# A third staging place for late operand steps, weight sums ahead of stores on GpSimd, and an earlier split of the next super's first pair

**Trace summary.** The page is one execution under the profiler, slowest core; times in us unless marked ns, Lnnn a source line. Parts: engine busy times, 40 slices in busy tenths (PEclk is TensorE's granted clock), DMA queues, the critical chain, the costliest instruction groups (busy, mean ns, idle before and its releaser), DMA issues.

```text
span 804.5 us, 13075 instructions
## 1 busy us (share of the span) xinstructions
PE 785.7 (98%) x5132; PEld 727.6 (90%) x5132; DVE 494.8 (62%) x709; ACT 365.2 (45%) x583; POOL 216.5 (27%) x275
## 2 busy tenths in 40 slices
PE   8999999999999999999999996999999999999998
PEld 7999999988888888888889885999999999999998
DVE  6866655564446554435542775787466886576874
ACT  4544443433334333334333664645365644466543
POOL 2430344403330323305320563302143202232000
PEclk9999999999999999999999999999999999999999
DMA  7653266434343353403546435698425697423683
GB/s 262 211 170 124 89 203 204 150 115 136 128 157 114 105 171 114 148 1 119 187 166 192 174 133 207 232 403 322 144 78 184 216 409 284 150 75 110 205 268 129
DMA packets 50956, 140.58 MB, mean 175 GB/s; under 512 B 7504, under 2 KB 15440, under 8 KB 50896
## 3 DMA queue, kind: packets, MB, share of 16 engines
q1 hardware_dynamic: 39648, 96.75, 34.7%
q0 software_dynamic: 11104, 42.74, 15.3%
q10 hardware_dynamic: 144, 0.26, 0.1%
HBM read 99.88 MB, written 35.91 MB: 169 GB/s over the span
## 4 chain that ended last, share of the span: by engine, by line
PE 86%; DVE 6%; DMA 2%; POOL 2%; ACT 1%; issue 1%; SPq 1%; DVEq 0%; ACTq 0%
PE psum L1221 8%; PE psum L1222 8%; PE psum L1223 8%; PE psum L1208 8%; PE psum L1209 7%; PE psum L1210 7%; PE psum L1353 6%; PE psum L1355 6%; PE psum L1354 6%; PE psum L1317 6%; PE psum L1319 6%; PE psum L1318 6%; PE psum L1165 1%; DMA t_lo<-o 1%; PE psum L1131 1%
## 5 line engine op out<-in xcount | busy, mean ns | idle before, releaser
L921 DVE TENSOR_TENSOR pool_words<-psum,pool_words 128x512 f32<-128x512 f32 (+1 forms) x80 | 50.6, 632 | 111.4 <-ACT pool_words L667 111.4
L1221 PE MATMUL psum<-g_hi,w_hi 128*128 128x512 f32 (+1 forms) x320 | 117.6, 367 | 0.1
L1223 PE MATMUL psum<-g_hi,w_lo 128*128 128x512 f32 (+1 forms) x320 | 117.5, 367 | 0.0
L1222 PE MATMUL psum<-g_lo,w_hi 128*128 128x512 f32 (+1 forms) x320 | 117.5, 367 | 0.0
L1208 PE MATMUL psum<-x_hi,w_hi 128*128 128x512 f32 (+1 forms) x300 | 111.9, 373 | 0.0
L1210 PE MATMUL psum<-x_hi,w_lo 128*128 128x512 f32 (+1 forms) x300 | 110.3, 368 | 0.0
L1209 PE MATMUL psum<-x_lo,w_hi 128*128 128x512 f32 (+1 forms) x300 | 110.2, 367 | 0.0
L1317 PE MATMUL psum<-w_hi 128*128 128x384 f32 x288 | 98.4, 342 | 10.7 <-ACT pool_words L777 8.6
L667 ACT ACTIVATE pool_words<-psum 128x512 f32<-128x512 f32 (+1 forms) x80 | 44.3, 553 | 134.4 <-PE psum L1210 124.4
L1319 PE MATMUL psum<-w_hi,w_lo 128*128 128x384 f32 x288 | 97.5, 339 | 0.0
L1318 PE MATMUL psum<-w_lo,w_hi 128*128 128x384 f32 x288 | 97.5, 339 | 0.0
(11 more groups left out here) (144 smaller groups left out, 1585.5 us busy)
## 6 DMA issues: line engine op xcount, KB each, us to landing
w_hi<-s_hi SPq DMA_DIRECT2D x42, 512.0 KB, 5.7
w_lo<-s_lo SPq DMA_DIRECT2D x42, 512.0 KB, 7.2
w_hi<-t_hi SPq DMA_DIRECT2D x18, 384.0 KB, 6.4
w_lo<-t_lo SPq DMA_DIRECT2D x18, 384.0 KB, 7.7
w_hi_words<-w SPq DMA_DIRECT2D x11, 512.0 KB, 3.4
w_lo_words<-w SPq DMA_DIRECT2D x11, 512.0 KB, 3.5
pool_words<-qT SPq DMA_DIRECT2D x18, 256.0 KB, 4.1
pool_words<-v SPq DMA_DIRECT2D x18, 256.0 KB, 4.8
```

The source lines that it names most:

```text
L1221: pe.matmul(ps, w_hi[:, 1, cols], g_hi[:, s, here], start=f == 0, stop=False)
L1222: pe.matmul(ps, w_hi[:, 1, cols], g_lo[:, s, here], start=False, stop=False)
L1223: mm = pe.matmul(ps, w_lo[:, 1, cols], g_hi[:, s, here], start=False, stop=f == FT - 1)
```

**Timings so far.**

| what | before |
|---|---|
| median of 3 runs | 806.36 us (805.9 to 807.44) |
| profiled execution, its own time | 806.29 us |
| span of the profiled execution | 804.5 us |
| TensorE matmul busy | 785.7 us (98%) |
| VectorE busy | 494.8 us (62%) |
| ScalarE busy | 365.2 us (45%) |
| GpSimd busy | 216.5 us (27%) |
| idle before L1317, all supers | 10.7 us, 8.6 us of it until ScalarE's L777 |

**Reference program.**

```python
def reference(q, k, v, moe_w_in, moe_w_out, moe2_w_in, moe2_w_out):
    # softmax attention inside chunks of 64; 4 batches, 8 heads, 576 positions, head size 64
    x = attention(q, k, v)                                    # 2304 tokens x 512
    h = x @ moe_w_in;  y = (h - tanh(h)) @ moe_w_out          # 512 -> 2048 -> 512
    h = y @ moe2_w_in; g = h * tanh(log1p(exp(h)))            # the gate is mish(h)
    return g @ moe2_w_out                                     # 2304 x 512
```

**Modification.** The last seven steps get a new order of staging places: 0, 2, 1, 0, 2, 0, 2 instead of 0, 1, 0, 1, 0, 0, 0. Place 2 is the part of `g_hi` and `g_lo` that unit 2 of the first super writes, so unit 2 waits for the last store from it. GpSimd takes `add_in` ahead of `store_step` in the loop over pairs, and ahead of the last store after it. The split of part 0 of the next super's first pair moves from unit 3 into the last pair, parts 1 and 2 from unit 7 to unit 3.

```diff
-STEP_PLACE = [0 if k >= EARLY_STEPS + 4 else k % 2 for k in range(len(STEPS))]
+STEP_PLACE = [k % 2 for k in range(EARLY_STEPS)] + [0, 2, 1, 0, 2, 0, 2]
...
+        o_hi.append(g_hi[:, :, :].rearrange("p a n -> p (a n)")[:, WIDE:2 * WIDE])
+        o_lo.append(g_lo[:, :, :].rearrange("p a n -> p (a n)")[:, WIDE:2 * WIDE])
...
             for s in range(SUPERS):
                 for j in range(PAIRS):
+                    if 2 <= j + 1 < PAIRS:
+                        add_in(PAIRS * s + j + 1)
                     if s == 0 and j >= 2:
                         store_step(EARLY_STEPS + j - 2)
-                    if 2 <= j + 1 < PAIRS:
-                        add_in(PAIRS * s + j + 1)
+                if s + 1 < SUPERS:
+                    add_in(PAIRS * (s + 1))
                 if s == 0:
                     store_step(EARLY_STEPS + 6)
                 if s + 1 < SUPERS:
-                    add_in(PAIRS * (s + 1))
                     add_in(PAIRS * (s + 1) + 1)
...
             def load_tokens(s, i):
-                for place in range(2):
+                for place in range(3 if s == SUPERS - 1 else 2):
...
                     elif s > 0 and j < 2:
-                        act.wait_ge(product_ready, 7 * PAIRS * s)
+                        act.wait_ge(product_ready, 7 * (PAIRS * s - 1 + j))
...
                 place = STEP_PLACE[k]
-                if k > 1:
+                if stored_before(k, place) > 0:
                     act.wait_ge(step_stored[place], stored_before(k, place))
...
+                if u == 2:
+                    act.wait_ge(step_stored[2], stored_before(len(STEPS), 2))
                 if u >= G_UNITS:
...
                     if j + 2 < PAIRS:
                         in_hi(n + 2, 0)
+                    if j == PAIRS - 1 and s + 1 < SUPERS:
+                        in_hi(n + 1, 0)
...
                     if more and at == 3:
-                        in_hi(after, 0)
+                        in_hi(after, 1)
+                        in_hi(after, 2)
...
-                    if more and at == 7:
-                        in_hi(after, 1)
-                        in_hi(after, 2)
...
                     keep_c21(n)
+                    if j == PAIRS - 1 and s + 1 < SUPERS:
+                        in_lo(n + 1, 0)
                     if s == 0 and j > 0:
                         step_lo(EARLY_STEPS + j - 1)
...
                     if more and at == 3:
-                        in_lo(after, 0)
+                        in_lo(after, 1)
+                        in_lo(after, 2)
...
-                    if more and at == 7:
-                        in_lo(after, 1)
-                        in_lo(after, 2)
```

More of the change, by code:

```diff
@@ L330, in build @@
         y_kept, y_moved = sem("y_kept"), sem("y_moved")
-        raw_loaded, step_stored = [[sem(f"{n}{r}") for r in range(2)] for n in ("raw_loaded", "step_stored")]
+        raw_loaded, step_stored = [[sem(f"{n}{r}") for r in range(3)] for n in ("raw_loaded", "step_stored")]
         weight_sums, token_sums = sem("weight_sums"), sem("token_sums")
```

**Effect.** The kernel now needs 1.8% more time.

| what | before | after |
|---|---|---|
| median | 806.13 us (805.73 to 807.44, 4 runs) | 819.84 us (818.48 to 822.45, 4 runs) |
| ratio, 95% interval | | 1.0175 (1.0155 to 1.0196) |
| span of the profiled execution | 804.5 us | 817.5 us (its own time 819.32 us) |

The kernel is slower by 13.7 us, 1.75%. The first matmul of the second super's pairs starts at 567.25 us in the trace of before and at 580.39 us after, 13.1 us later; the spans differ by 13.0 us. So the whole loss arises inside the first super.

The account below looks back on a forecast made before the run. TensorE was taken to bound the kernel nearly everywhere, except in the first super's products, where the change acts. Terms +6.7 + 3 - 1 = +8.7 us on 806.13 us gave 815 us, range 808 to 821, with slower at 0.87.

Parts of the forecast that it names:

- the wait that was named: Ahead of unit 2 in the first super: unit 2 now waits for the last step's store, after some 9 us of idle TensorE.
- The gain that was eaten: First super's pairs: the sixth late step's 6.90 us wait goes, but three pairs pay 2.3 us more each, 6.9 us.
- The clock in the pairs: Behind TensorE's old 5.35 us hole: about 3 us of slow clock come back, but lie inside the new idle.
- unit 2's start: First super's units: unit 2 starts at about 518.5 us instead of being ready at 511.80, 6.7 us late.
- The clock behind the hole: After the new idle of TensorE ahead of unit 2: the clock slows again and costs 3 us.
- The earlier split: First super: splitting the next pair earlier gives back about 1 us.

**Why the prediction was right, and where it fell short.**

The prediction was 815 us, from 808 to 821; 819.84 us was measured. The direction held, the time is near the top of the range, and the wait that was named is the one that decided. The sum was +8.7 us and the change cost 13.7; one term was much too small, and another came out near its size for another reason than the one given.

**The main cause.** The third staging place is the operand slot of output unit 2, and the last late step is the last thing made in the first super's pairs. So unit 2 cannot be prepared until that step has been split, stored and has landed. TensorE stood still for 12.2 us there (511.4 to 523.6 us) and ran its next 18 or so matmuls 0.32 us apart instead of 0.17. With the last step alone moved to a fourth place that nobody waits for, orders unchanged, that wait was 0.31 us and the time fell from 819.84 to 809.48 us, 10.4 of the 13.7 us. The second cost, 8.3 to 9.3 us, is GpSimd's new order in the pairs; the freed places give 6.3 us against the two.

**The gain that was eaten, right.** The forecast was that the sixth late step loses its 6.9 us wait for a staging place, and that three pairs pay 2.3 us each, since GpSimd now makes four weight sums before it stores the step and sums the tokens that ScalarE waits for. Measured: those three late steps took 11.7 us instead of 9.6 to 9.8, about 2.1 us more each; the third step, which pays no token sum, took 0.7 us more; and the sixth step's split ended at 500.83 us against 500.81 before. Had GpSimd's order in the pairs been left alone, the gain would have stayed: with that order put back the time fell from 819.84 to 811.54 us, and with the fourth place from 809.48 to 800.19 us, below the kernel before.

**The clock in the pairs, half right.** The forecast was that the slow clock after the old 5.35 us hole, 3 us, comes back and is then lost again in the new idle stretch. The clock behind the old hole did come back (1.00 from 500 to 510 us in place of 0.72). But three waits of 2.2 to 3.1 us took the hole's place, and the granted clock fell to a mean of 0.83 in two of the windows of 10 us around them. TensorE began the units 1.5 us earlier than before (506.16 against 507.61 us) and was through with unit 1 at 511.4 against 511.8 us. This did not touch the sum, since unit 2 was not ready. The order in the pairs costs 8.3 to 9.3 us, where three times 2.1 is 6.3. Part of the rest goes with this clock: the third and sixth steps, which need no token sum, took 7.8 us each in the two kernels with GpSimd's old order put back, 8.5 and 7.7 in the changed kernel, and 10.2 and 8.8 in the kernel with the fourth place, where the clock fell three times. No run changed the clock by itself.

**The step that failed: unit 2's start, 518.5 us forecast, 523.58 measured.** The term was mis-sized by 5.1 us. The forecast had the last step split by 509.4 us, the second half of its store issued from 513.3, landed about 4 us later, and 1.8 us of conversion and split behind that. First, the store was issued from 514.66 us, 1.4 us late: the last step's conversion started at 505.47 us, 1.2 us after its token sum, since it had to wait for the fifth step's store from the same third place, a wait that the forecast did not have; ScalarE and VectorE then did all behind it later, the step's split ended at 511.18, and the first of GpSimd's four sums took 1.37 us and not 0.73, beside a VectorE instruction. Second, the store took 6.9 us to land, not 4, which is 2.9 us: SyncE's loads of the next operands, which the end of units 0 and 1 sets free, were in flight on the same DMA engines. The three stores of late steps in the kernel before from 480 us on landed after 9.3, 3.5 and 4.6 us; the 9.3 us was the one with SyncE's loads beside it from the start, the 4.6 us had them from 1 us after its issue. In the six other kernels that were run, the last store had such loads beside it and took 5.5 to 8.0 us. No run took the loads away, so their share is argued. Third, 513.3, 4 and 1.8 add up to 519.1 and not to 518.5, and conversion and split took 2.0 us.

**The clock behind the hole, right.** 3 us were forecast, 18 x 0.15 = 2.7 us measured. The Trainium skill, "TensorE: Matmul & The Clock Gate", section "Wait — 56ns, not 53.3ns?", gives the start-to-start of matmuls at the lower clock as the number of columns over 1.2 GHz, which is an estimate of 0.32 us for 384 columns; the trace agrees (524.06 to 524.38 us).

**The earlier split: the size came out, but not by the split.** 1 us was forecast as given back. Unit 2 starts 11.7 us later and 2.7 us go to the clock, 14.4 together, and the second super begins 13.1 us later: 1.3 us came back in the units. But in the two kernels with the last step in the fourth place, one with GpSimd's new order and one with the old, which have the same earlier split, the stretch from unit 2 to the second super took 55.9 us (514.73 to 570.66) and 55.4 us (505.44 to 560.88), against 55.4 us before. So the split gives nothing there, and the forecast term was met by luck. The 1.3 us is mostly two short waits for VectorE, ending at 520.6 and 525.5 us before, that are absent behind the long wait, where TensorE ran slowly and the other engines were ahead of it; that this is the reason was not tested.

**Not foreseen in the experiments.** With the last step put back into the place of the step before it, the kernel still took 815.17 us, since that place has two waits of its own (3.5 us for the step before, 3.9 us for the output part kept there). With the last store ahead of the next super's sums, 816.62 us: of the 12.2 us wait 10.6 remained.

**What to carry to other kernels.**

A borrowed buffer is free only when its last reader is done, and for a staged store that is the landing, not the issue; ask who writes the buffer next and when, and lend it to an early step rather than to the last. When an engine with an in-order list serves two consumers, moving one job ahead delays the other by the whole job: here 3.3 us of sums stood in front of a 1.85 us token sum that another engine needed at once. Where one edit that should remove a wait doesn't move the time as hoped, look in its trace for the next wait on the same object before the theory is given up.

**What the runs showed that was not expected.**

- Waits shorter than the one that slowed the clock before were enough: in the changed kernel a wait of 3.13 us ahead of L1322, a matmul line of the pairs, and another of 0.24 us behind it, was followed by matmuls at half rate. In the kernel before, waits of 0.91 and 0.50 us in the same place were not. In the kernel with the fourth place waits of 2.58 and 0.82 us were followed by such matmuls, and in the changed kernel waits of 2.20 and 0.82 us were not.

The kernel after, TensorE:

```profile
460.58 0.41 PE L1322 MATMUL psum<-w_hi 128*128 128x384 f32 x1 [3.13 <-ACT pool_words L782]
462.68 0.66 PE L1322 MATMUL psum<-w_hi 128*128 128x384 f32 x1 [0.24 <-DVE w_hi_words L1021]
```

- GpSimd's sums of 128x256 took 0.72 us while VectorE was idle, and nearly double beside VectorE's work on two SBUF operands. In the kernel with the fourth place:

```profile
512.31 0.95 DVE L950 TENSOR_TENSOR pool_words<-pool_words 128x768 fp32r<-128x768 f32 x1
512.47 1.39 POOL L375 TENSOR_TENSOR w_hi_words<-w_hi_words 128x256 f32<-128x256 f32 x1 [4.95 <-DVE w_lo L866]
513.94 1.33 POOL L377 TENSOR_TENSOR w_hi_words<-w_hi_words 128x256 f32<-128x256 f32 x1
```

The Trainium skill, "GPSIMD Engine Reference", section "1. Specifications", names this contention: GpSimd's SBUF interfaces are shared with VectorE, and VectorE instructions with two SBUF inputs contend for them. The trace agrees, 1.33 to 1.39 against 0.72 us.
